# The causal mask of attention scores: from the row maximum on VectorE to a matmul on TensorE

### What is the reference?

```python
# q, k, v: (4, 8, 576, 64)
scores = scale * np.matmul(q, k.transpose(0, 1, 3, 2))
causal = np.triu(np.ones((S, S), dtype=bool), k=1)
bias = -(cum[:, :, :, None] - cum[:, :, None, :])
scores = np.where(causal, -1000000000.0, scores + np.minimum(bias, 0.0))
scores = scores - np.max(scores, axis=-1, keepdims=True)
attn = np.exp(scores)
attn = attn / (np.sum(attn, axis=-1, keepdims=True) + 1e-09)
return np.matmul(attn, v)
...
```

### What was edited?

The mask is now added by TensorE: behind the two matmuls of a full block comes a third one, with the bf16 identity as the weights and the 128 x 128 bf16 mask as the moving operand, which accumulates into the block's diagonal 128 columns. The last block gets one of 64 columns. VectorE takes a plain negated maximum and writes only that. ScalarE exponentiates with scale 1. GpSimd no longer builds the wide mask.

```diff
-        mask_last = ab("mask_last", [P, S], BF16)
-        mask_wide = ab("mask_wide", [P, FULL * P], BF16)
+        mask_last = ab("mask_last", [P, LAST], BF16)
...
-            nc.gpsimd.memset(mask_last[:, MAIN], 0.0)
-            nc.gpsimd.memset(mask_wide[:, 0:3 * P], 0.0)
-            nc.gpsimd.tensor_copy(mask_wide[:, 3 * P:4 * P], mask_bf[:, :])
...
-                                     bias=nmax[:, n:n + 1], scale=-1.0, accum_out=sums[:, n:n + 1]).then_inc(exped[u][i], 1)
+                                     bias=nmax[:, n:n + 1], accum_out=sums[:, n:n + 1]).then_inc(exped[u][i], 1)
...
-                masked_max(nmax[:, n:n + 1], sbank[:, i, 0:W_P[i]],
-                           mask_wide[:, FULL * P - W_P[i]:FULL * P]).then_inc(maxed[u][i], 1)
+                nc.vector.tensor_reduce(nmax[:, n:n + 1], sbank[:, i, 0:W_P[i]], AX_X, ALU.max,
+                                        negate=True).then_inc(maxed[u][i], 1)
...
-                masked_max(nmax[:, n:n + 1], sbank[:, 0:2, 0:HALF],
-                           mask_last[:, :].rearrange("p (a n) -> p a n", a=2)).then_inc(last_maxed, 1)
+                nc.vector.tensor_reduce(nmax[:, n:n + 1], sbank[:, 0:2, 0:HALF], mybir.AxisListType.XY, ALU.max,
+                                        negate=True).then_inc(last_maxed, 1)
...
-                score(sbank[:, i, 0:w], c, slice(at, at + P), slice(0, w), True, True).then_inc(scored[u][i], 1)
+                score(sbank[:, i, 0:w], c, slice(at, at + P), slice(0, w), True, False)
+                nc.tensor.matmul(sbank[:, i, P * i:P * (i + 1)], ident_bf[:, :], mask_bf[:, :], start=False,
+                                 stop=True).then_inc(scored[u][i], 1)
...
-                        mm = score(sbank[:, a, 0:HALF], sets(m) + u, Q_LAST[u], slice(a * HALF, (a + 1) * HALF),
-                                   u == 0, u == 1)
-                mm.then_inc(last_scored, 1)
+                        score(sbank[:, a, 0:HALF], sets(m) + u, Q_LAST[u], slice(a * HALF, (a + 1) * HALF),
+                              u == 0, u == 1 and a == 0)
+                nc.tensor.matmul(sbank[:, 1, HALF - LAST:HALF], ident_bf[:, :], mask_last[:, :], start=False,
+                                 stop=True).then_inc(last_scored, 1)
```

More of the change, by code:

```diff
@@ L349, in moe_block @@
         FIRST_SHARES = 3
-        LARGEST = 3.0e38
         wide_of = [sbank[:, 2 * i:2 * i + 2, :].rearrange("p a n -> p (a n)") for i in range(2)]
@@ L485, in _ @@
             for r in (TOP, BOTTOM):
-                nc.gpsimd.tensor_copy(mask_last[r, FULL * P:S], mask_bf[r, r])
+                nc.gpsimd.tensor_copy(mask_last[r, :], mask_bf[r, r])
                 nc.gpsimd.tensor_copy(fold[r, :], ident[r, r]).then_inc(late_sets, 1)
@@ L590, in last_exps @@
                 nc.scalar.activation(probs4[:, 0:S].rearrange("p (a n) -> p a n", a=2), sbank[:, 0:2, 0:HALF], ACT.Exp,
-                                     bias=nmax[:, n:n + 1], scale=-1.0, accum_out=sums[:, n:n + 1]).then_inc(last_exped, 1)
+                                     bias=nmax[:, n:n + 1], accum_out=sums[:, n:n + 1]).then_inc(last_exped, 1)
             def probs_out(u, n, m):
@@ L683, in low_k @@
                 nc.vector.tensor_sub(k2[c][:, MAIN], obank[:, 0, :], k1[c][:, MAIN].bitcast(F32)).then_inc(k_low, 1)
-            def masked_max(least, scores, mask):
-                return nc.vector.tensor_tensor_reduce(scores, scores, mask, -1.0, LARGEST, ALU.add, ALU.min, least)
             def row_max(u, i, m):
```

### What did one profiled run look like?

One profiled execution on the slowest core, in us unless ns is written; L12 is line 12 of the kernel. 1 busy time (PEld: TensorE's weight loads), 2 busy tenths in 40 slices (PEclk: granted clock), 3 DMA queues, 4 the chain that ended last, 5 costly groups with the idle time before them and its releaser, 6 DMA issues.

```text
span 815.6 us, 15406 instructions
## 1 busy us (share of the span) xinstructions
PE 746.7 (92%) x4901; PEld 641.7 (79%) x4902; DVE 460.1 (56%) x1021; ACT 346.1 (42%) x750; POOL 198.6 (24%) x374
## 2 busy tenths in 40 slices
PE   4799999999799999999999955799999999999892
PEld 2688888988688998997988935588888888887772
DVE  7689888998526334435424548457364574554221
ACT  2478777777533044044134123335334434351110
POOL 4268888655400000000000001112212212112121
PEclk9999999999999999999999975799999999999997
DMA  6724333431000001001001048716244454301010
GB/s 159 234 59 90 80 68 85 92 85 40 17 0 1 2 1 58 0 0 58 0 0 58 2 148 323 256 30 252 93 187 162 166 200 157 128 28 53 18 51 12
DMA packets 80925, 70.44 MB, mean 86 GB/s; under 512 B 61352, under 2 KB 61352, under 8 KB 80842
## 3 DMA queue, kind: packets, MB, share of 16 engines
q1 hardware_dynamic: 76874, 58.52, 22.9%
q0 software_dynamic: 4000, 11.28, 4.2%
HBM read 59.72 MB, written 11.90 MB: 88 GB/s over the span
## 4 chain that ended last, share of the span: by engine, by line
PE 86%; DVE 4%; SPq 4%; issue 2%; DMA 2%; ACT 1%; POOL 0%; POOLq 0%; ACTq 0%; DVEq 0%
PE sbank L1143 27%; PE sbank L1736 10%; PE sbank L1738 10%; PE sbank L1737 10%; PE tbank L780 4%; PE sbank L809 3%; PE obank L853 3%; PE sbank L810 3%; PE obank L780 3%; PE obank L1191 2%; PE obank L859 2%; SPq L407 1%; PE tbank L1721 1%; PE tbank L1761 1%; PE obank L1761 1%
## 5 line engine op out<-in xcount | busy, mean ns | idle before, releaser
L1532 POOL DMA_INDIRECT out_dram<-y,sid x25 | 25.3, 1010 | 217.7 <-DVE y L1697 214.3
L1521 POOL COPY gid<-slots 128x1 int32 (+1 forms) x25 | 6.4, 255 | 291.3 <-DVE slots L1421 282.9
L1736 PE MATMUL sbank<-w_high,xsT_h 128*128 x184 | 75.0, 408 | 2.0 <-DVE xsT_l L1661 1.8
L1245 DVE TENSOR_TENSOR w_low<-w_low,w_high (+1 forms) x64 | 74.0, 1218 | 0.7 <-ACT w_high L1601 0.3
L1738 PE MATMUL sbank<-w_low,xsT_h 128*128 x184 | 72.7, 395 | 0.0
L1737 PE MATMUL sbank<-w_high,xsT_l 128*128 x184 | 72.3, 393 | 0.0
L584 ACT ACTIVATE probs<-sbank,nmax 128x128 f32<-128x128 f32 (+3 forms) x128 | 67.5, 535 | 10.5 <-DVE nmax L687 10.1
L1736 PE MATMUL sbank<-w_high,hidT_h 128*128 x176 | 71.0, 404 | 0.1
L809 PE MATMUL sbank<-k,q 128*128 128x256 f32 (+1 forms) x192 | 69.5, 373 | 0.8 <-ACT probs L584 0.8
L1601 ACT CAST w_high<-w_low (+1 forms) x64 | 62.3, 1052 | 16.5 <-SPq L1490 16.5
L1738 PE MATMUL sbank<-w_low,hidT_h 128*128 x176 | 68.9, 391 | 0.0
(11 more groups left out here) (249 smaller groups left out, 1925.8 us busy)
## 6 DMA issues: line engine op xcount, KB each, us to landing
w_low<-in_moe_w_dram SPq DMA_DIRECT2D x16, 2048.0 KB, 13.7
k_raw<-in_k_dram SPq DMA_DIRECT2D x32, 128.0 KB, 2.5
q_raw<-in_q_dram SPq DMA_DIRECT2D x32, 128.0 KB, 2.6
v_raw<-in_v_dram SPq DMA_DIRECT2D x32, 128.0 KB, 2.3
x_dram<-x SPq DMA_DIRECT2D x4, 1024.0 KB, 4.4
win_raw<-in_moe_w_in_dram SPq DMA_DIRECT2D x1, 2048.0 KB, 8.6
wsg_raw<-in_moe_w_sg_dram SPq DMA_DIRECT2D x1, 1152.0 KB, 6.2
wout_raw<-in_moe_w_out_dram SPq DMA_DIRECT2D x1, 1024.0 KB, 10.8
```

Source lines behind the costliest of these rows:

```text
L1245: nc.vector.tensor_sub(w, w.bitcast(F32), piece(w_high, high_place, i).bitcast(F32)).then_inc(wlow_done, 1)
L1736: nc.tensor.matmul(dst, xh, wh, start=first, stop=False)
```

### What were the times without the change?

| | before |
|---|---|
| median of 3 runs, us | 816.31 |
| profiled execution: its time, us | 817.29 |
| profiled execution: its span, us | 815.6 |
| TensorE (PE) busy, whole span | 746.7 us, 92% |
| VectorE (DVE) busy, whole span | 460.1 us, 56% |
| ScalarE (ACT) busy, whole span | 346.1 us, 42% |
| masked maxima on VectorE, 128 of the full blocks | 60.4 us |
| the two score matmuls (L809, L810) | 69.5 and 60.1 us |
| mean granted clock of TensorE | 0.964 |

### What was expected?

The prediction took TensorE to bound the attention stage: 144 mask matmuls at 0.085 us add 12.2 us, less 1 us from VectorE's lighter work, about 11 us more. It forecast 827 us, with a range from 821 to 834 us.

### Did it help?

New time over old: 1.0116, so slower.

The changed kernel takes 825.23 us (median of 4 runs, 823.78 to 826.71) against 816.03 us of the kernel before (4 runs, one more than in the table above): a ratio of 1.0116 with a 95% interval of 1.0087 to 1.0145, which is 7 to 12 us more. The profiled execution took 827.3 us with a span of 825.5 us, 9.9 us over the span of before.

What follows compares the result with a forecast made beforehand.

Steps and rivals of the forecast that it cites:

- What bounds the stage: Attention stage: TensorE is the limit, busy 159.2 of 160 us up to 200 us; VectorE, about nine tenths busy, isn't waited for.
- 0.085 us for each of nine matmuls: Mask matmuls on TensorE's path, nine a pair, 144 in all: 144 x 0.085 = 12.2 us more.
- a weight load that shows behind so short a matmul: At a mask matmul, its own weight load or the next one could show, raising the price to about 0.11 us.
- The estimate of 1 us for the first and last pairs: First and last pair: VectorE's plain maximum, without the 0.14 us accumulator read, shortens a few latencies, 1 us less in all.
- the upper price of 0.11 us: Most that a mask matmul costs, about a 128-column transpose's time; the bounds were said to give 8 and 16 us.
- The strongest way to the other side: Attention: VectorE stalls TensorE unseen; 0.2 us back at 144 maxima outweighs the matmuls, about 810 us; faster by over 0.5%: 0.06.

### Why was the prediction right?

**What bounds the stage.** The prediction said that TensorE alone sets the pace of the attention stage, with VectorE at nine tenths but not waited for. That held. With the mask matmuls added and VectorE's old masked maximum kept, the kernel took 824.93 us beside 814.45 us for the kernel before, 10.5 us more (interval 9.3 to 12.0); the change as a whole, timed separately, took 825.23 beside 816.03 us, 9.2 us more (7 to 12). The intervals overlap, and the stages of the two traces differ by 0.2 us. With VectorE's part of the change alone and no mask matmul, the period of a pair stayed at 11.4 us. **The main cause of the loss is the 144 mask matmuls on TensorE, which had no free time for them: they lengthen each pair from 11.4 to 12.19 us, and the lighter VectorE frees nothing that TensorE could use.** The maximum over 512 columns went from 0.72 to 0.69 us in the mean with the read of 0.14 us behind it gone, but off the path.

**The size.** The prediction took 0.085 us for each of nine matmuls, 0.77 us a pair, and 12.2 us in all. The period grew by 0.78 us. That the two agree so closely is in part luck, because 0.085 us was chosen between bounds of 0.065 us (a matmul's columns and a little overhead) and 0.11 us (what a transpose takes), and the price is put together otherwise: a mask matmul of 128 columns takes 0.07 us of the chain and the one of 64 takes 0.04; 0.05 us more come at each of two places, where a score matmul in fp32r follows directly and starts late. Moving these two masks behind the next block's score matmuls brought the period from 12.19 to 12.06 us. Doubling each mask matmul cost 0.056 us for the second. The prediction had named a weight load that shows behind so short a matmul as what could raise the price. The weight loads of the changed kernel fit that. These are timeline rows of the weight loads (start, us, what), each time the load for a mask matmul (L808) and the one for the matmul behind it:

```profile
136.64 0.10 PEld L808 LDWEIGHTS sbank<-mask_bf,ident_bf 128*128 128x128 bf16 x1
136.65 0.20 PEld L800 LDWEIGHTS sbank<-k,q 128*128 128x128 f32 x1
...
137.00 0.10 PEld L808 LDWEIGHTS sbank<-mask_bf,ident_bf 128*128 128x128 bf16 x1
137.01 0.14 PEld L771 LDWEIGHTS obank<-ident,k_raw 128*128 128x128 f32 x1
```

The score matmul's load ends at 136.85, 0.02 us before the mask matmul does (136.87), and the score matmul is late. Behind the next mask the load of a transpose (L771) takes 0.14 us and ends at 137.15, 0.08 us before that mask matmul does (137.23), and the transpose isn't late. No run changes the load alone, so the cause of the 0.05 us is argued and not shown.

The Trainium skill, in TensorE: Matmul & The Clock Gate, section Back-to-back issue gap, gives 134 cycles for a lone warm matmul of 128 columns, at 2.4 GHz 56 ns, and about 81 ns for one in a stream of pairs of weight load and matmul. The 0.056 us of the second mask matmul agree with the first figure; the 0.07 us of the first one lie between the two. Every matmul here has a weight load of its own (5046 loads for 5045 matmuls), which is the page's second case, and yet both lie below its 81 ns.

**The whole.** Forecast was 827 us, 11 us more, from 12.2 us for the matmuls and 1 us given back by VectorE; the timed difference is 9.2 us, with an interval of 7 to 12 us. In the two profiled executions the stage, taken from the first to the last of the groups of twelve matmuls by v that come once a pair, grew by 9.25 us and not by 11: before the change, a few pairs took up to 12.0 us because k and q landed late, behind v in the order of the loads. Those 1.8 us are gone in the one trace of each of three other kernels: with the loads issued earlier (stage 166.33 instead of 168.07 us), with only VectorE's work lightened (166.29 us), and with only the masks added to TensorE (no wait left, period 12.19 us). But the earlier loads left the timed kernel at 814.52 against 814.45 us, so that these waits probably belong to that profiled execution more than to the kernel, and they don't explain why the timed difference is below 11 us.

**The estimate of 1 us for the first and last pairs.** The prediction took 1 us off, because a lighter VectorE would shorten the latencies there. At the last pairs it does not: from the thirteenth group of twelve matmuls to the last the kernel before takes 29.34 us and the one with VectorE lightened alone takes 29.34 us; the one with the masks alone takes 30.99 us and the changed one 31.00 us. At the first pairs the traces can't tell. The first group of twelve starts at 48.69 us before and at 48.74 us after the change, though 18 mask matmuls, some 1.3 us, come before it. About a microsecond of them was hidden there by a lower clock in the kernel before (the last section has the rows). In the traces of three kernels without mask matmuls the group starts at 47.4 to 48.7 us, in those of three with them once each at 47.9 to 48.7 us. The start moves by more than the effect, with the wait for k and q and with the clock. So the term of 1 us has no support where it can be read. That its sum lands near the measured difference, which is below the 12.5 us that 16 pairs at 0.78 us would make, is luck.

**The sums.** With the 1 us taken off, the upper price of 0.11 us gives 14.8 us and not 16, and 0.2 us given back at 144 maxima would be 28.8 us, which would end near 800 us and not at 810. Neither touches the forecast of 11 us more.

**The strongest way to the other side** was that VectorE holds TensorE back in stalls that the waits don't show. The run with VectorE lightened alone showed a period of 11.4 us, as before, so there were none such in an ordinary pair, and the last pairs showed none either.

What stays open: the interval of the timed difference does not tell 9.2 from 11 us, and whether late k and q loads cost the kernel before a part of a microsecond in its timed runs can't be said. What the lighter VectorE does at the first pairs is open too.

### What carries over to other kernels?

Before work moves from one engine to another, read the chain over one period of the pipeline. If it runs through one engine alone with no waits, every instruction that is added there counts with the time by which it delays its successor, and what is taken from an engine that isn't waited for, here one at nine tenths, gives nothing back. Take that price from neighbouring matmuls in the chain, not from their listed duration, and add the delay of a large matmul that comes directly behind a short one: put short ones together or ahead of transposes. When a part of a computation is left out for an experiment, ask first whether anything later depends on the data.

### What did the runs show of the hardware?

The granted clock of TensorE between 38 and 42 us, just after its waits at the start, was 0.70 in the kernel before and 1.00 in the changed one. Rows of the kernel before:

```profile
34.00:38.00 4.00, 1.91 (x11) 1.38 (x12) 1.61 (x5) 1.45 (x4) 0.00 (x0) 0.88 0.47 107
38.00:42.00 4.00, 4.00 (x23) 3.85 (x24) 3.46 (x12) 2.85 (x10) 1.34 (x3) 0.70 0.48 106
```

and of the changed kernel:

```profile
34.00:38.00 4.00, 1.91 (x14) 1.23 (x12) 1.45 (x2) 1.24 (x3) 0.25 (x1) 1.00 0.47 105
38.00:42.00 4.00, 3.85 (x30) 3.16 (x31) 3.80 (x11) 3.33 (x12) 1.65 (x3) 1.00 0.53 120
```

The value of 0.70 is a mean over the stretch. A transpose takes 0.21 us in the chain of the kernel before at 39.89 us and 0.11 us at 132.97 us, where the clock is 1.00: the lower of the two levels of the clock, and then the upper one again. From 37.92 to 40.75 us the chain of the kernel before takes 2.83 us for thirteen transposes and score matmuls, which at the full clock take some 1.7 us. That hid about a microsecond of the added work in these two profiled executions. In both TensorE was busy for 1.91 of the 4 us ahead; in the 14 us before these, from 20 to 34 us, it was busy for 9.89 us in the kernel before and for 10.61 us in the changed one. It isn't a property of the change: the kernel with doubled masks had 0.66 and 0.92 in the same two stretches, after a wait of 2.6 us for k and q.
